# Block 1's norm one step ahead, a wider change of layers, four spare mix places, and p10's bank read twice by VectorE

## The chip, the cores and the metric

The kernel runs on one core of a Trainium2 chip. The metric is the device time of one execution in microseconds; a kernel's time is the median of several runs. The kernel before takes 858.69 us (three runs, 855.9 to 859.01).

## What is computed

A recurrent attention (four batches, eight heads, 768 steps, head size 48) is followed by two feed-forward layers on 3072 tokens, all in float32:

```python
# attention: state = w * state + k_t v_t^T ; y_t = r_t (state + u k_t v_t^T)
x = attn.reshape(3072, 384)
h = np.maximum(np.maximum(x @ w1, x @ w2), x @ w3)        # 384 -> 768
x = h @ w_out                                             # 768 -> 384
rms = np.sqrt(np.mean(x * x, axis=-1, keepdims=True) + 1e-06)
xn = x / rms * rms_g
g, val = xn @ w_gate, xn @ w_val                          # 384 -> 1536
out = (g / (1 + np.exp(-g)) * val) @ w_out2               # 1536 -> 384
```

## The kernel before

The order of work on each engine is written out by hand; semaphores alone tie the engines together. Every product of float32 numbers is made of three matmuls: each operand is split into a high part (rounded, made by ScalarE) and a low part (the rest, a subtraction of two SBUF operands, made by VectorE or GpSimd), and hi x hi, hi x lo and lo x hi are added in PSUM.

**Layer 1** goes in seven groups of tokens (SIZES, 256 to 512 tokens). A group has six steps f; a step has four parts on TensorE: w1, w2, w3 (nine matmuls each, three banks) and "out", the projection of the step before (nine). ScalarE copies w1's bank (copy_w1), VectorE takes the maxima with w2's and w3's banks, ScalarE makes the high part of h (hidden_hi), VectorE the low part (hidden_lo). The attention runs in slots between these parts, all but the last group. In the last group the slots are empty, and each engine's `tail` function does the norm of the 512-token blocks there: squares (ScalarE), their sums (GpSimd, add_squares), the high and low part of the sum (sum_high on ScalarE, sum_low on VectorE into ssh and ssl), two matmuls with ones (mean_square on TensorE, placed by MEANS), the root (ScalarE), reciprocal and normalise (VectorE). Block 5 is normed in layer 2's first two half units, since its tokens are the last.

**Layer 2** works on three slabs s of two blocks each. A fast matrix product replaces the 18 block products of 2 x 3 by 3 x 3 blocks with 15 "mixes" (p1 to p15): for each, a sum or difference of token blocks (GpSimd, token_sum; t0, t1, t2 and p4b are intermediate sums) is split into high (high_tokens, ScalarE) and low (low_tokens, VectorE) parts, which lie in "places" (homes). Each slab has eight half units n (24 in all), four pairs of a gate and a value half. A half unit does all 15 mixes on TensorE, three matmuls each (mixed_product), in the order OPENING (n = 0, 1; three banks X, Y, Z) or STEADY (two banks X, Y); a mix waits until the bank's former content is taken. ScalarE copies some banks out (snapshot), VectorE combines the others with them (read), so that six results a, b, c, d, e, g stand at the end. For c and d, p10's bank is copied by ScalarE to a tile h; VectorE subtracts with h for d (L1597) and GpSimd for c (make_t6, L673). In an odd half unit the gate results have gone through silu, and GpSimd multiplies the two (product), ScalarE and GpSimd split the products (product_high, product_low), and TensorE projects them (project2, nine per half unit from n = 2, 18 at the end), placed between the mixes by FILL. So a half unit from n = 2 on has 24 triples of matmuls.

The mixes of the next slab are made in the last two half units of a slab (i = 6, 7) and the first of the next (i = 0), by the tables HI_AT and LO_AT; a place is free once the old slab's last product that reads it is done, and two spare places let the first two be made early. The mixes of slab 0 are made in the last group's `tail`. Weights of half unit n come by SP's queue (load_mix) two half units ahead, once p9 of n - 2 is done.

Line numbers: token_sum L619 to L667 (t2 at L656), make_t6 L673, product L680, product_low L688, matmuls of layer 1 L792 to L794, mean_square L850, mixed_product L920 to L922, sum_high L1118, root L1122, product_high L1228, snapshot L1246 on (p15 L1254, p6 L1258, p1 L1262, p3 L1268, p10 L1272, p7 L1276), sum_low L1514, normalise L1527, low_tokens L1541, read L1580 on (p2 L1582, p1 L1585, p5 L1588, p8 L1591, p12 L1594, p10 L1597, p14 L1600, p13 L1604, p11 L1607, p4 L1610, p9 L1613).

Of the kernel before, what the change touches and what calls it, by code (L numbers as in the profile page):

```python
# [22 lines left out]
F32 = mybir.dt.float32  # L23
F32R = mybir.dt.float32r
# [58 lines left out]
MEANS = {(1, "w2"): 0, (2, "w2"): 1, (3, "w2"): 2, (4, "w2"): 3, (5, "w2"): 4}  # L83
# [17 lines left out]
STEADY = ("p15", "p6", "p2", "p1", "p5", "p3", "p8", "p12", "p10", "p7", "p14", "p13", "p11", "p4", "p9")  # L101
# [3 lines left out]
FILL = {"p15": 1, "p2": 1, "p5": 1, "p8": 1, "p10": 1, "p14": 1, "p11": 1, "p4": 2}  # L105
# [6 lines left out]
RESULTS = (("e", 0, 1, "p8"), ("d", 2, 1, "p10"), ("b", 1, 1, "p13"), ("c", 2, 0, "p11"), ("g", 1, 0, "p4"), ("a", 0, 0, "p9"))  # L112
# [51 lines left out]
def summed(s, op):  # L164
# [4 lines left out]
HI_AT = {6: {"p10": (0,), "p13": (1,)},  # L169
         7: {"p15": (2,), "p2": (3,), "p5": (4,), "p8": (5,), "p12": (6,), "p14": (7,), "p13": (8,)},  # L170
         0: {"p15": (9, 10), "p2": (11,), "p3": (12,), "p8": (13,), "p10": (14,)}}
LO_AT = {6: {"p7": (0,), "p4": (1,)},
         7: {"p6": (2,), "p5": (3,), "p3": (4,), "p12": (5,), "p7": (6,), "p13": (7,), "p4": (8,)},
         0: {"p15": (9,), "p6": (10,), "p5": (11,), "p3": (12,), "p12": (13,), "p7": (14,)}}


def mixes_at(table, n, name):

    s, i = divmod(n, HALF)
    if i not in table or name not in table[i] or (s == 0 if i == 0 else s + 1 == NS):  # L180
        return []
# [21 lines left out]
def build(nc, rT, kT, r, k, v, w, u, uc, wA, gv, wo, gamma, outT):  # L203
    ctx = ExitStack()
    with ctx:
# [1491 lines left out]
```

## Time and profile before

| | us |
|---|---|
| median of three runs | 858.69 |
| the profiled execution | 857.0 |
| its span, first to last instruction | 855.3 |
| TensorE busy | 811.9 |
| GpSimd busy | 504.5 |
| VectorE busy | 487.6 |
| ScalarE busy | 390.5 |
| mean granted clock of TensorE | 0.984 |

The profiled execution is one more run beside the three. Times inside it are microseconds from its first instruction. PE is TensorE, PEld its weight loads, DVE VectorE, ACT ScalarE, POOL GpSimd. A row of a timeline has start, duration, engine, line, operation, output <- inputs, shape and count, and in brackets how long the engine stood idle before it and what ended that. Matmuls are pipelined: the distance of two starts, not the duration, is what one costs. PEclk is the granted clock as a share of 2.4 GHz.

### The profile page before, as it was taken

Reading aid. Unit: us, or ns where it says so; the run is one execution under the profiler, and the core shown is the slowest. Engines: PE = TensorE matmul, PEld = TensorE weight load, DVE = VectorE, ACT = ScalarE, POOL = GpSimd, SP = SyncE. Lnnn points to the kernel's source line nnn. Section 1 sums busy time; section 2 is a strip of 40 time slices with the busy share of each in tenths; the row PEclk is TensorE's granted clock in tenths of the full one; section 3 lists DMA queues with packets and bytes.
Section 4 is the critical chain, followed back from the end, with each engine's and each line's share of the span. In section 5 each row is a group of like instructions: output and inputs, shape, how many; then the busy total and the mean of one; then the engine's idle time right before and its main releaser. Section 6 shows DMA issues by size and latency. Waiting matters only on the chain. (4 is left out here: it accounts for less than half of the span.)

```text
span 855.3 us, 13855 instructions
## 1 busy us (share of the span) xinstructions
PE 811.9 (95%) x5076; PEld 652.7 (76%) x5076; DVE 487.6 (57%) x797; ACT 390.5 (46%) x836; POOL 504.5 (59%) x431
## 2 busy tenths in 40 slices
PE   8999999999999999998779999889999988999998
PEld 6799877777877877886557777667878756788786
DVE  5776554554554444377756755775674585444441
ACT  3755444444444443544665343444533444443342
POOL 4625476486476464237364767876375795645646
PEclk8999999999999999999789999999999999999999
DMA  8824444544544541340062322224423322343401
GB/s 257 265 68 126 124 145 138 178 156 130 175 155 132 172 146 37 112 185 1 1 221 108 114 111 95 94 96 177 166 94 113 150 96 75 121 167 106 171 1 74
DMA packets 55428, 108.05 MB, mean 126 GB/s; under 512 B 4897, under 2 KB 40801, under 8 KB 55361
## 3 DMA queue, kind: packets, MB, share of 16 engines
q1 hardware_dynamic: 48352, 86.68, 29.9%
q10 hardware_dynamic: 7008, 20.50, 6.5%
q8 instruction: 40, 0.66, 0.3%
q14 instruction: 28, 0.22, 0.1%
HBM read 85.53 MB, written 20.45 MB: 124 GB/s over the span
## 5 line engine op out<-in xcount | busy, mean ns | idle before, releaser
L920 PE MATMUL h_b<-XRh,Wh 128*128 128x512 f32 x232 | 95.3, 411 | 20.4 <-DVE hB L1600 7.3
L792 PE MATMUL h_b<-xh,Wh 128*128 128x512 f32 (+1 forms) x246 | 92.2, 375 | 0.1
L921 PE MATMUL h_b<-XRl,Wh 128*128 128x512 f32 x232 | 91.3, 394 | 0.0
L922 PE MATMUL h_b<-XRh,Wl 128*128 128x512 f32 x232 | 91.1, 393 | 0.0
L793 PE MATMUL h_b<-xl,Wh 128*128 128x512 f32 (+1 forms) x246 | 89.2, 362 | 0.0
L794 PE MATMUL h_b<-xh,Wl 128*128 128x512 f32 (+1 forms) x246 | 88.7, 361 | 0.0
L688 POOL TENSOR_TENSOR hl<-x,hh 128x512 fp32r<-128x512 f32 x48 | 63.4, 1322 | 31.1 <-ACT hh L1228 30.9
L920 PEld LDWEIGHTS h_b<-XRh,Wh 128*128 128x128 f32 x232 | 43.9, 189 | 44.5 <-DVE XRl L1541 8.0
L1357 DVE COPY_PREDICATED A<-mask,at_b 128x512 f32<-128x512 uint32 x46 | 34.2, 743 | 70.4 <-issue 49.1
L1002 ACT ACTIVATE A<-ident,cur 128x128 f32<-128x128 f32 x192 | 61.2, 392 | 17.6 <-DVE cur L1341 16.7
L541 POOL TENSOR_TENSOR rd<-rbuf,PR 112x256 f32<-112x256 f32 x47 | 41.4, 882 | 43.2 <-PE at_b L786 32.0
L920 PE MATMUL h_b<-xh,Wh 128*128 128x512 f32 x118 | 47.1, 399 | 10.6 <-issue 8.9
L680 POOL TENSOR_TENSOR x<-x,hA 128x512 f32<-128x512 f32 x24 | 31.9, 1330 | 37.9 <-DVE x L1591 37.9
L792 PEld LDWEIGHTS h_b<-xh,Wh 128*128 128x128 f32 x246 | 46.3, 188 | 9.0 <-issue 1.1
L980 ACT CAST hh<-hB 128x512 fp32r<-128x512 f32 (+1 forms) x41 | 23.0, 560 | 65.6 <-DVE hB L1390 65.6
L588 POOL TENSOR_TENSOR x<-x,whi 128x768 fp32r<-128x768 f32 (+2 forms) x24 | 42.2, 1787 | 17.2 <-ACT whi L1055 17.1
L794 PEld LDWEIGHTS h_b<-xh,Wl 128*128 128x128 f32 x246 | 46.4, 189 | 7.5
L922 PEld LDWEIGHTS h_b<-XRh,Wl 128*128 128x128 f32 x232 | 44.0, 190 | 9.5
L793 PEld LDWEIGHTS h_b<-xl,Wh 128*128 128x128 f32 x246 | 46.4, 189 | 6.3
L921 PEld LDWEIGHTS h_b<-XRl,Wh 128*128 128x128 f32 x232 | 44.0, 190 | 7.7
L792 PE MATMUL y_b<-hh,Wh 128*128 128x512 f32 (+1 forms) x130 | 48.7, 374 | 0.0
L793 PE MATMUL y_b<-hl,Wh 128*128 128x512 f32 (+1 forms) x130 | 48.6, 374 | 0.0
(283 smaller groups left out, 2227.2 us busy)
## 6 DMA issues: line engine op xcount, KB each, us to landing
Wh<-mix_hi_dram SPq DMA_DIRECT2D x24, 960.0 KB, 4.7
Wl<-mix_lo_dram SPq DMA_DIRECT2D x24, 960.0 KB, 6.8
mix_hi_dram<-whi ACTq DMA_DIRECT2D x8, 960.0 KB, 4.5
kbuf<-in_kT SPq DMA_DIRECT2D x24, 256.0 KB, 3.8
rbuf<-in_rT SPq DMA_DIRECT2D x24, 256.0 KB, 4.8
knbuf<-in_k SPq DMA_DIRECT2D x24, 192.0 KB, 2.6
vbuf<-in_v SPq DMA_DIRECT2D x24, 192.0 KB, 4.9
x<-in_wA SPq DMA_DIRECT2D x6, 768.0 KB, 7.8
```

The source lines that it names most:

```text
L541: nc.gpsimd.tensor_tensor(rd[0:R, q % 3], rbuf[0:R, q // 2 % RING, own(q), :], PR[0:R, own(q), :], ALU.mult).then_inc(r_prepped, 1)
L588: last = nc.gpsimd.tensor_tensor(part.bitcast(F32R), part, whi[:, at:at + part.shape[1]].bitcast(F32), ALU.subtract)
L680: nc.gpsimd.tensor_tensor(tile(n, letter), tile(n, letter), tile(n - 1, letter), ALU.mult).then_inc(prod_ready, 1)
L688: nc.gpsimd.tensor_tensor(slots_l[k % 3], tile(2 * u + 1, RESULTS[j][0]), slots_h[k % 3].bitcast(F32), ALU.subtract).then_inc(prod_lo, 1)
L792: nc.tensor.matmul(bank[:, 0:n], hi, xhi, start=first, stop=False)
L793: nc.tensor.matmul(bank[:, 0:n], hi, xlo, start=False, stop=False)
L794: return nc.tensor.matmul(bank[:, 0:n], lo, xhi, start=False, stop=last)
L920: nc.tensor.matmul(bank, hi, xhi, start=name in HEADS_OF_CHAINS, stop=False, skip_group_check=True)
L921: nc.tensor.matmul(bank, hi, xlo, start=False, stop=False, skip_group_check=True)
L922: nc.tensor.matmul(bank, lo, xhi, start=False, stop=True, skip_group_check=True).then_inc(done[name], 1)
L1002: last = nc.scalar.mul(A[:, q % 3, half, e, :], ident[:], cur[:, c % 2, h:h + 1])
L1357: nc.vector.copy_predicated(A[:, q % 3], mask[:, None, None].bitcast(U32).broadcast_to([P, 2, DUO, C]), bank[:, :, 0:DUO * C].rearrange("s ...
```

## The change

- Front: TensorE does the scores of q 4 before group 0 instead of behind group 0's first part.
- Last group: block 1 is squared, summed and rooted one step ahead, so that normalise(0) and normalise(1) stand in steps 1 and 2 (before 2 and 3); mean squares 0 and 1 stand behind step 0's "out" and step 1's w2. Low mixes of slab 0: eight in the `tail` (before 14), seven in half unit 0; high mixes twelve and three.
- Half unit 1: sum_squares, sum_low, mean square and root of block 5 stand earlier; ScalarE's root follows p7 instead of the whole half unit.
- p10's bank isn't copied: VectorE reads it twice, for d and for c; make_t6 and tile h go. p13 stands before p14 and p4 before p11 in STEADY, results g before c, and FILL moves the projections behind the other bank's mixes.
- Four spare places (before two), in the room of ssh, ssl and two blocks of rms; GpSimd waits for the last mean square before it writes there. HI_AT, LO_AT and GpSimd's order of sums at the slab boundaries change.

```diff
-MEANS = {(1, "w2"): 0, (2, "w2"): 1, (3, "w2"): 2, (4, "w2"): 3, (5, "w2"): 4}
+MEANS = {(0, "out"): 0, (1, "w2"): 1, (3, "w2"): 2, (4, "w2"): 3, (5, "w2"): 4}
-STEADY = ("p15", "p6", "p2", "p1", "p5", "p3", "p8", "p12", "p10", "p7", "p14", "p13", "p11", "p4", "p9")
+STEADY = ("p15", "p6", "p2", "p1", "p5", "p3", "p8", "p12", "p10", "p7", "p13", "p14", "p4", "p11", "p9")
-FILL = {"p15": 1, "p2": 1, "p5": 1, "p8": 1, "p10": 1, "p14": 1, "p11": 1, "p4": 2}
+FILL = {"p6": 1, "p1": 1, "p3": 1, "p12": 1, "p7": 2, "p14": 1, "p11": 1, "p9": 1}
-    spots, spare = [dict(zip(OPENING, range(15)))], [15, 16]
+    spots, spare = [dict(zip(OPENING, range(15)))], [15, 16, 17, 18]
-        spare = old[-2:]
+        spare = old[-4:]
-HI_AT = {6: {"p10": (0,), "p13": (1,)},
-         7: {"p15": (2,), "p2": (3,), "p5": (4,), "p8": (5,), "p12": (6,), "p14": (7,), "p13": (8,)},
-         0: {"p15": (9, 10), "p2": (11,), "p3": (12,), "p8": (13,), "p10": (14,)}}
-LO_AT = {6: {"p7": (0,), "p4": (1,)},
-         7: {"p6": (2,), "p5": (3,), "p3": (4,), "p12": (5,), "p7": (6,), "p13": (7,), "p4": (8,)},
-         0: {"p15": (9,), "p6": (10,), "p5": (11,), "p3": (12,), "p12": (13,), "p7": (14,)}}
+HI_AT = {6: {"p12": (0, 1), "p11": (2, 3)},
+         7: {"p2": (4,), "p8": (5, 6), "p13": (7, 8)},
+         0: {"p15": (9,), "p6": (10,), "p3": (11,), "p12": (12,), "p7": (13, 14)}}
+LO_AT = {6: {"p7": (0, 1)},
+         7: {"p15": (2, 3), "p3": (4,), "p7": (5, 6)},
+         0: {"p15": (7, 8, 9), "p3": (10,), "p7": (11, 12), "p13": (13,), "p14": (14,)}}
+FIRST_HI = {"p15": (12, 13), "p3": (14,)}
+FIRST_LO = {"p15": (8, 9), "p1": (10,), "p12": (11,), "p10": (12,), "p7": (13,), "p8": (14,)}
...
-            def make_t6(n):
-                pool.wait_ge(taken["p10"], n + 1)
-                pool.wait_ge(t4_ready, n + 1)
-                nc.gpsimd.tensor_tensor(tile(n, "c"), tile(n, "c"), tile(n, "h"), ALU.subtract).then_inc(t6_ready, 1)
...
+            scores(Q0, at_b)
             for g in range(NG):
                 group(g)
...
-                    if n == 1 and name == "p4":
+                    if n == 1 and name == "p7":
                         mean_square(NG2 - 1)
...
                 if name == "p10":
                     dve.wait_ge(taken["p5"], n + 1)
-                    nc.vector.tensor_tensor(d, tile(n, "h"), d, ALU.subtract).then_inc(c32_ready, 1)
+                    nc.vector.tensor_tensor(d, bank, d, ALU.subtract).then_inc(c32_ready, 1)
+                    dve.wait_ge(t4_ready, n + 1)
+                    nc.vector.tensor_tensor(c, c, bank, ALU.subtract).then_inc(taken[name], 1)
...
             def tail(f, part):
                 if part == "w2":
-                    if f in (2, 3):
-                        reciprocal_rms(f - 2)
+                    if f == 1:
+                        sum_low(1)
+                    if f in (1, 2):
+                        reciprocal_rms(f - 1)
+                    if f == 4:
+                        low_tokens(0, ORDERS[0][2])
                     if f == 5:
-                        for name in ORDERS[0][5:8]:
-                            low_tokens(0, name)
+                        low_tokens(0, ORDERS[0][5])
```

## Rows read from the trace of the kernel before

**Rows 1.** The page's first part: busy us, share of the span, instructions.
```profile
PE 811.9 (95%) x5076; PEld 652.7 (76%) x5076; DVE 487.6 (57%) x797; ACT 390.5 (46%) x836; POOL 504.5 (59%) x431
```

**Rows 2.** Stretches: the idle one, then half units 0, 1, 2, 6, 7, 8, 10, 16.
```profile
core 0: us, PE busy (x) PEld busy (x) DVE busy (x) ACT busy (x) POOL busy (x), PEclk, DMA share, GB/s
401.88:410.97 9.09, 0.16 (x2) 0.03 (x1) 6.37 (x7) 2.77 (x6) 7.25 (x5) 0.73 0.00 0
410.97:426.58 15.61, 15.36 (x55) 11.89 (x56) 11.68 (x18) 11.45 (x21) 2.78 (x2) 0.83 0.00 1
426.58:440.33 13.75, 11.54 (x48) 8.56 (x47) 9.62 (x13) 8.89 (x17) 5.34 (x5) 1.00 0.57 200
440.33:463.22 22.89, 19.68 (x73) 15.42 (x72) 11.37 (x16) 11.34 (x18) 15.83 (x12) 0.85 0.24 87
...
514.68:533.14 18.46, 16.95 (x73) 13.36 (x72) 10.92 (x13) 7.97 (x14) 14.93 (x12) 1.00 0.28 107
533.14:554.42 21.28, 17.61 (x73) 13.13 (x72) 16.81 (x18) 10.59 (x19) 17.12 (x12) 1.00 0.25 94
554.42:575.20 20.78, 17.38 (x73) 13.20 (x72) 15.35 (x17) 9.90 (x18) 16.71 (x11) 1.00 0.25 95
...
591.79:608.55 16.76, 16.64 (x74) 13.44 (x72) 10.93 (x15) 8.21 (x15) 9.58 (x8) 1.00 0.32 118
...
699.66:722.02 22.36, 19.01 (x73) 14.35 (x72) 15.37 (x17) 9.90 (x18) 16.70 (x11) 0.92 0.24 89
```

**Rows 3.** TensorE's timeline: a run of 36 matmuls, and half unit 0's first.
```profile
371.96 0.39 PE L792 MATMUL h2y_b<-xh,Wh 128*128 128x512 f32 x1
...
379.89 0.39 PE L794 MATMUL h_b<-xh,Wl 128*128 128x512 f32 x1
...
410.97 0.77 PE L920 MATMUL h_b<-xh,Wh 128*128 128x512 f32 x1 [8.93 <-issue]
```

**Rows 4.** VectorE's timeline in the last group of layer 1.
```profile
358.35 0.69 DVE L1395 TENSOR_TENSOR hl<-hB,hh 128x512 fp32r<-128x512 f32 x1 [0.69 <-ACT hh L980]
...
366.96 1.75 DVE L1395 TENSOR_TENSOR hl<-hB,hh 128x512 fp32r<-128x512 f32 x1 [0.69 <-ACT hh L980]
...
386.71 2.07 DVE L1527 SCALAR_TENSOR_TENSOR x<-x,gcol,rms 128x512 f32<-128x512 f32 x3
...
408.52 1.75 DVE L1541 TENSOR_TENSOR XRl<-x,XRh 128x512 fp32r<-128x512 f32 x1
410.19 0.68 DVE L1390 TENSOR_TENSOR hB<-h2y_b,hB 128x512 f32<-128x512 f32 x1
```

**Rows 5.** GpSimd's timeline: the sum t2 of slab 0.
```profile
402.18 1.56 POOL L656 TENSOR_TENSOR xt<-x 128x512 f32<-128x512 f32 x1 [1.32 <-DVE XRl L1541]
```

**Rows 6.** TensorE's timeline in half unit 2: first projection, p2, a later matmul.
```profile
444.40 0.77 PE L792 MATMUL h2y_b<-hh,Wh 128*128 128x512 f32 x1 [3.21 <-ACT rms L1122]
...
447.10 0.63 PE L920 MATMUL h_b<-XRh,Wh 128*128 128x512 f32 x1
...
450.49 0.40 PE L922 MATMUL h_b<-XRh,Wl 128*128 128x512 f32 x1
```

**Rows 7.** VectorE's timeline in half unit 6: p10, two low mixes, p14.
```profile
524.75 1.78 DVE L1597 TENSOR_TENSOR xraw<-xraw 128x512 f32<-128x512 f32 x1 [0.61 <-ACT xraw L1272]
526.46 1.77 DVE L1541 TENSOR_TENSOR xl<-xl_sum,xh 128x512 fp32r<-128x512 f32 x1
528.16 0.67 DVE L1600 TENSOR_TENSOR hB<-hB,h_b 128x512 f32<-128x512 f32 x1
...
531.90 0.73 DVE L1541 TENSOR_TENSOR xl<-xl_sum,xh 128x512 fp32r<-128x512 f32 x1
```

**Rows 8.** GpSimd's timeline in half unit 6: make_t6.
```profile
525.94 1.75 POOL L673 TENSOR_TENSOR hB<-hB,xraw 128x512 f32<-128x512 f32 x1
```

**Rows 9.** TensorE's timeline at the start of layer 1: first hidden part, scores.
```profile
24.87 1.53 PE L804 MATMUL h_b<-xraw,x 128*128 128x256 f32 x6 [1.73 <-DMA xraw<-p]
26.33 0.67 PE L755 MATMUL at_b<-rd,kd 48*64 48x128 f32 x16
```

**Rows 10.** TensorE's timeline near the end: a projection that waits.
```profile
843.73 0.50 PE L792 MATMUL h2y_b<-Wh 128*128 128x512 f32 x1 [0.97 <-POOL Wl L688]
```

More of the change, by code:

```diff
@@ L693, in _ @@
                 add_squares(b, 1)
-            token_sum(0, "p15")
-            token_sum(0, "p6")
+            for op in SUM_OPS[0][:4]:
+                token_sum(0, op)
             add_squares(4, 0)
             add_squares(4, 1)
-            for op in SUM_OPS[0][2:]:
+            for op in SUM_OPS[0][4:]:
                 token_sum(0, op)
@@ L726, in _ @@
                     product(n, 0)
-                    make_t6(n)
                     if i == 7 and s + 1 < NS:
-                        token_sum(s + 1, "p12")
+                        for op in ("t2", "p12"):
+                            token_sum(s + 1, op)
                     product(n, 1)
@@ L732, in _ @@
                     product(n, 2)
-                    if i == 7 and s + 1 < NS:
-                        token_sum(s + 1, "p14")
                     product_low(u, 1)
@@ L863, in group @@
                             project(g - 1, F1 - 1)
-                        if g == 0 and (f, part) == (0, "w1"):
-                            scores(Q0, at_b)
                         if (f, part) in work:
@@ L1096, in group @@
                     slot_work(f, "out")
+                    if tail is not None:
+                        tail(f, "w3")
                     if f == 0 and g > 0:
@@ L1191, in tail @@
                             square(0, c)
+                        for c in range(KC):
+                            square(1, c)
                     if f in (1, 2, 3):
@@ L1194, in tail @@
                             square(f + 1, c)
+                    if f == 1:
+                        root(0)
                     if f == 4:
[L1196 removed]
+                        for name in ORDERS[0][3:5]:
                             high_tokens(0, name)
                     if f == 5:
[L1199 removed]
+                        for name in ORDERS[0][8:10]:
                             high_tokens(0, name)
[L1201 to L1202 removed]
+                if part == "w3":
+                    if f == 0:
+                        act.wait_ge(gv_stored, 64 * HALF)
+                        sum_high(0)
+                if part == "out":
+                    if f == 0:
+                        sum_high(1)
+                    if f in (2, 3, 4):
                         sum_high(f)
[L1204 to L1207 removed]
+                    if f == 1:
+                        root(1)
+                    if f > 2:
                         root(f - 1)
+                    if f == 3:
+                        for name in ORDERS[0][:3]:
+                            high_tokens(0, name)
                     if f == 4:
[L1210 removed]
+                        for name in ORDERS[0][5:8]:
                             high_tokens(0, name)
                     if f == 5:
[L1213 removed]
+                        load_silu()
+                        for name in ORDERS[0][10:12]:
                             high_tokens(0, name)
[L1215 removed]
             group(NG - 1, tail)
@@ L1284, in _ @@
                         high_tokens(*mix)
-                    if n == 0 and name == "p15":
-                        high_tokens(0, "p9")
                     if n % 2 == 0:
@@ L1320, in _ @@
                         keep_x2(NG - 1)
-                if n == 1:
-                    root(NG2 - 1)
-                    load_silu()
+                    if n == 1 and name == "p7":
+                        root(NG2 - 1)
+                        load_silu()
             for j in range(2, 6):
```

110 lines of the change are left out of this document (49 added, 61 removed).

## The prediction

> **What bounds the kernel.** I read the page's first part, then stretches cut at the first matmul of each of layer 2's 24 half units, then the timelines of the stretches that lose time. TensorE is busy 95% of the span [rows 1]; no other engine is over 59%. 36 matmuls in a row, 371.96 to 379.89, start 0.227 us apart [rows 3], so a half unit from 2 on, 72 matmuls, needs 16.3 us. The reader is to see in [rows 2] how much more each takes. Before half unit 0 TensorE idles 9.1 us. Half units 0, 1 and 2 (54, 47 and 72 matmuls, least times 12.2, 10.7 and 16.3) take 15.6, 13.8 and 22.9, which loses 3.4, 3.1 and 6.6. The first slab boundary (half units 6, 7, 8: 18.5, 21.3, 20.8) loses 2.1, 5.0 and 4.5, sum 11.6; the second (14, 15, 16) repeats the first two within 0.05 us, and half unit 16 takes 22.4, sum 13.1. An undisturbed even half unit such as 10 loses 0.4. So 22.2 us lie at the change of layers and 24.7 at the two boundaries; the change can win hardly anywhere else.
>
> What ends each wait: half unit 0 starts just after VectorE's last maximum, which stood behind low mixes of 1.75 us [rows 3, 4]. Those waited for GpSimd's t2, itself held until VectorE had made p2's low mix [rows 5]. In half unit 2 the first layer-2 projection waits for block 5's root, and the matmuls after it start 0.42 apart (eight in the 3.4 us to 450.49), the 1.2 GHz level [rows 6]. At the boundaries a low mix, both operands in SBUF, takes 1.77 us where GpSimd works and 0.73 where it doesn't, and p10's subtraction, fed by ScalarE's copy, likewise 1.78; a read with a bank among its operands takes 0.67 there [rows 7].
>
> **The change, part by part.**
> Front: the scores of q 4 move ahead of group 0. TensorE idles 1.73 us there for a transfer, and the scores take 0.6 to 0.67 [rows 9]. They fit into that wait: -0.6; at worst 0, if their own inputs come late.
>
> Last group of layer 1: block 1's squares, sums and root move one step ahead. Two mean squares now come where TensorE has no other work queued. The first waits for ssl 0. Its three links are the high copy on ScalarE (about 0.6, ready near 358.9), then block 0's low part of h and ssl, both SBUF-only, and GpSimd now adds block 1's squares at that moment; so each takes the 1.75 of the row under GpSimd [rows 4] instead of 0.69. That low part started at 358.35; TensorE is there about 0.5 later, after nine matmuls. I get ssl 0 at 361.5: +2.7, at least +0.8. The second stands directly behind the w2 product, and VectorE must first do the maximum and ssl 1 (0.69 + 0.69, to 1.75): +2.3, at least +1.5. In return normalise(1) ends near 385.8 instead of 388.8 [rows 4], and POOL's sums start 3 us sooner. p2's low mix now stands behind h's low part and ssl 4 of step 4 and ends near 400.9; t2 starts at 401.0, not 402.2 [rows 5]; p12's high and low mix follow, and the last maximum ends near 409.2 (before 410.87 [rows 4]). TensorE is free at 407.0, so it idles 2.3 us instead of 9.1, and I take it that the clock stays up.
>
> Half unit 0: the mixes p7 on (seven low, three high) move into it. ScalarE does h's high part, the root, a table load and two high mixes before it copies p15's bank (413.0). VectorE has 12 reads (p10's bank twice) and five low mixes behind p2's read at 415.2: 17 x 0.65 = 11 us, so its last read ends at 427.2, as before. TensorE's gain of 4 us is used up here; half unit 1 starts at 426.3, before 426.6 [rows 2].
>
> Half unit 1: make_t6, the copy h and the SBUF-only subtraction go, and sum_squares and sum_low come sooner. VectorE's reads chain without a wait: half unit 2 starts at 438.8 instead of 440.3 [rows 2]. The mean square comes after p7, and the root follows the first product on ScalarE: ready at 440.0. The projection that needs it goes after p6, at 440.4, where it was 444.4 [rows 6]. ScalarE still loads the silu table and copies p15's bank, so p2 starts at 442.8; before, 447.1 [rows 6]. That is -4.3, and the eight slow matmuls from 447.1 to 450.5 cost 3.4 instead of 1.8: -1.6. Less 0.3 for short waits: -5.6 for the change of layers. Ends: +1 (the gap drops the clock once more, 13 matmuls x 0.2 = 2.6, and all mixes are contended) and -13 (both mean squares at their least and mixes at 0.7).
>
> Steady half units: GpSimd loses 1.75 us of t6 per half unit [rows 8], ScalarE 0.6; VectorE gains one read of 0.67. In the new order every bank has again two matmul slots, 1.36 us, between its matmul and the next that writes it, enough for a read of 0.67 and two semaphores. p10's bank, read twice, has four. I count no new stall. Of the 3.8 us that half units outside the boundaries lose to p1's addition and p5's read, half should go, since GpSimd is idle then: -1.9, from 0 to -3.4.
>
> By the Trainium skill, VectorE: DVE Perf Modes, section "The TRN2 errata", a PSUM source costs 62 cycles of 0.96 GHz more than an SBUF one; the two new bank reads would then cost 0.13 us more per half unit, and over five VectorE-bound ones the sum would shrink by 0.7. The rows give no such difference.
>
> Boundaries: low mixes go from 2, 7, 6 to 2, 5, 8 over the three half units; reads from 33 to 36, and the three contended subtractions (1.78) become bank reads. VectorE's work by the rows: 36 x 0.66 + 15 x 1.55 (GpSimd busy 81% there [rows 2]) + 2.5 for p1 = 49.6, against 50.9 before and 49.4 of TensorE. Worked slot by slot, half unit 6 still loses 1.7 (two low mixes ahead of p13's read), 7 loses 3.3 (ScalarE waits at p2 for p5's sum, then two low mixes before p13), 8 loses 2.7 (three low mixes ahead of p2's read): 7.7 of 11.6 and 13.1: -3.9 and -5.4. The spare places let the first four sums start without waiting for old ones. Ends: 0 and -14 for both.
>
> End: TensorE waits 0.97 for GpSimd's last low products, which run back to back behind t6 [rows 10]; without its 1.8 us -1.0.
>
> Moved DMAs: none. SP's order is unchanged; its loads wait for p9, which moves with the rest. ScalarE's wait for the mix stores comes 1 us sooner than the old one, and they were issued in the group before.
>
> Sum: -0.6 - 5.6 - 1.9 - 9.3 - 1.0 = -18.4. The profiled execution took 857.0 (span 855.3 and 1.7 around it): 838.6. The median of the runs, 858.69, stands 1.7 above it: 840.3 us.
>
> **Rivals.**
> A, the change of layers gives nothing: mean-square stalls and seven deferred mixes eat what the shorter gap wins. For it: my own count loses 4 of 8 us in half unit 0. Against: the root comes 4 us sooner whatever happens there. 846.
> B, the boundaries give nothing: VectorE is bound there before and after, and eight low mixes now stand in half unit 8. For it: 49.6 is over TensorE's 49.4. Against: GpSimd loses 5 us in three half units. 850.
> C, the better end: GpSimd's lighter load removes most contention, boundaries lose 4 each and the two stalls are at their least: 830.
> D, slower: TensorE's clock stays low through half units 0 to 2. One idle stretch is replaced by many short ones there. In the rows it fell in half unit 2 after 3.2 us of waiting and recovered by 450.5 [rows 6]; a mean of 0.92 stands in half unit 16 with shorter waits, while half unit 7 with as much idle kept 1.00 [rows 2]. Their 173 matmuls take 73 us at 0.42, where the forecast gives the three half units 50 (39 of them matmuls): +23, so 863 where all are slow. It decides from some 150 slow matmuls on: below, the 10 idle microseconds and the other gains cover it.
> The Trainium skill, TensorE: Matmul & The Clock Gate, section "A second HAM failure mode: psum-queue depth-cycling", tells of short idles between groups that cycle PSUM banks and swing the clock; by that rule D would be the outcome. The trace agrees only for half unit 16; half unit 1 with 2.2 us of idle kept 1.00.
> E, the change does what it says, but each stall is replaced by an equal one (new order, new waits): 857 to 860.
>
> **How the numbers follow.** Forecast (834 to 846) 0.50; C 0.12; A 0.14; B 0.12; E 0.07; D 0.05. The range 829 to 852 takes in forecast, A, B and most of C and leaves out E, D and the best of C. A measurement of this kernel tells some 0.5%, 4.3 us, from no change: faster (under 854.4) is forecast, A, B and C, 0.88; same 0.07; slower 0.05.
>
> **What would show it.** Right: the idle before the first layer-2 matmul shrinks to 2 to 3 us; two waits of 1 to 3 us appear in the last group at the mean squares; half unit 2 has a granted clock of 1.00; half units 7 and 8 take about 19.5; GpSimd's busy time falls by some 40 us; p10's two reads take 0.69 each. Wrong: granted clock under 0.9 in half units 0 to 2; half units 6 to 8 together at 60 us or more; waits on p14's, p13's or p4's reads in undisturbed half units such as 10; or a wait for the scores at the front.

## The result, and the profile after

The changed kernel takes 833.73 us (median of four runs, 832.68 to 836.13), the kernel before 858.66 beside it. The medians lie 24.9 us apart. The ratio, taken of the means of the runs, is 0.972, interval 0.9691 to 0.9749: 2.8% are gone. The profiled execution took 833.62, its span is 831.9. The forecast was 840.3, from 829 to 852.

The first part of the page after, against [rows 1]:

```profile
PE 804.4 (97%) x5076; PEld 650.3 (78%) x5076; DVE 487.1 (59%) x821; ACT 374.1 (45%) x812; POOL 461.1 (55%) x407
```

GpSimd lost 43.4 us and 24 instructions, the t6 subtractions. VectorE has 24 more reads and the same busy time. TensorE has as many matmuls as before and is busy 7.5 us less, with a mean granted clock of 0.994 instead of 0.984.

The view of stretches after, half units 0, 1, 2, 4, 6, 7, 8 and 10, columns as in [rows 2]:

```profile
410.04:427.06 17.02, 14.35 (x55) 9.54 (x56) 12.98 (x21) 11.12 (x20) 1.32 (x1) 1.00 0.00 1
427.06:439.63 12.57, 11.60 (x49) 8.49 (x47) 9.70 (x15) 9.11 (x17) 5.17 (x5) 1.00 0.62 219
439.63:459.84 20.21, 17.51 (x73) 13.21 (x72) 12.19 (x17) 9.79 (x17) 13.30 (x10) 1.00 0.29 101
476.21:492.75 16.54, 16.54 (x74) 13.44 (x72) 12.92 (x17) 6.80 (x12) 9.07 (x7) 1.00 0.38 122
509.12:526.20 17.08, 16.87 (x73) 13.36 (x72) 10.85 (x15) 8.18 (x15) 13.86 (x11) 1.00 0.30 115
526.20:544.19 17.99, 16.93 (x74) 13.34 (x72) 12.00 (x18) 8.76 (x16) 12.63 (x10) 1.00 0.30 111
544.19:564.48 20.29, 17.66 (x73) 13.12 (x72) 17.05 (x21) 9.18 (x17) 14.33 (x10) 1.00 0.26 97
580.88:597.22 16.34, 16.34 (x74) 13.52 (x73) 11.55 (x17) 7.52 (x14) 6.34 (x6) 1.00 0.33 122
```

One row of before was not shown yet, half unit 4, the same view:

```profile
479.82:498.10 18.28, 17.27 (x74) 13.28 (x73) 13.44 (x15) 7.48 (x13) 12.28 (x9) 1.00 0.29 108
```

Cut at the first matmul of each half unit, the 23.4 us between the two spans lie here: all up to half unit 3 won 3.4 (its start moved from 463.22 to 459.84), 0.1 of it before the last group of layer 1 (its first matmul moved from 350.65 to 350.54); the boundaries 5.2 (half units 6 to 8) and 6.7 (14 to 16); half units 4 and 12 1.7 each; the other steady ones 3.2 together; the last 1.5. Half unit 10 went from 16.76 [rows 2] to 16.34.

TensorE's timeline after: the two new mean squares, the first and last matmul of a slow stretch, the first of half unit 0, and two waits in half unit 2 (against [rows 3, 6]):

```profile
361.27 0.50 PE L849 MATMUL at_b<-tail_r,onesr 128*128 128x512 f32 x1 [2.41 <-DVE tail_r L1520]
...
368.20 0.50 PE L849 MATMUL at_b<-tail_r,onesr 128*128 128x512 f32 x1 [2.10 <-DVE tail_r L1520]
...
369.71 0.63 PE L792 MATMUL h2y_b<-xl,Wh 128*128 128x512 f32 x1
...
372.69 0.58 PE L793 MATMUL h2y_b<-hh,Wl 128*128 128x512 f32 x1
...
410.04 0.47 PE L918 MATMUL h_b<-xh,Wh 128*128 128x512 f32 x1 [1.37 <-issue]
...
443.30 0.50 PE L918 MATMUL h_b<-XRh,Wh 128*128 128x512 f32 x1 [1.06 <-ACT xraw L1266]
...
447.47 0.50 PE L918 MATMUL h_b<-XRh,Wh 128*128 128x512 f32 x1 [1.51 <-DVE hB L1590]
```

The idle of 8.93 before half unit 0 [rows 3] is 1.37. The two waits of layer 1's last group and eight matmuls at 0.43 us each behind the second (369.71 to 373.11), where the others take 0.23, are the price. In half unit 2 the wait for the root is gone; p2 starts at 443.30 instead of 447.10 [rows 6], but the second wait, for VectorE's read of p2, is new. VectorE's timeline after, that read, then two low mixes and p2's read in half unit 8:

```profile
446.72 0.69 DVE L1590 TENSOR_TENSOR hB<-h_b,xraw 128x512 f32<-128x512 f32 x1 [4.53 <-POOL x L682]
...
545.40 1.78 DVE L1547 TENSOR_TENSOR XRl<-x,XRh 128x512 fp32r<-128x512 f32 x1
547.11 1.77 DVE L1547 TENSOR_TENSOR xl<-x,xh 128x512 fp32r<-128x512 f32 x1
548.80 0.68 DVE L1590 TENSOR_TENSOR hB<-h_b,xraw 128x512 f32<-128x512 f32 x1
```

GpSimd's timeline after at the same two places:

```profile
442.84 1.28 POOL L690 TENSOR_TENSOR hl<-x,hh 128x512 fp32r<-128x512 f32 x1 [1.00 <-ACT hh L1240]
444.07 2.51 POOL L682 TENSOR_TENSOR x<-x,hB 128x512 f32<-128x512 f32 x2
...
544.88 3.45 POOL L682 TENSOR_TENSOR x<-x,hB 128x512 f32<-128x512 f32 x2
548.29 1.72 POOL L682 TENSOR_TENSOR vx<-vx,xraw 128x512 f32<-128x512 f32 x1
```

The reader is to see two things. In half unit 2 the read of p2 waits 4.53 us for GpSimd's product (it is to write the tile that c's product is read from), and GpSimd had waited 1.00 for ScalarE's high part. In half unit 8 the contention of [rows 7] is still there: VectorE's low mix with both operands in SBUF takes 1.77, GpSimd's product 1.73 (3.45 for two) instead of 1.26 (2.51 for two), while a read with a bank takes 0.68 at the same moment. The Trainium skill, SBUF — State Buffer, section "Who interferes with whom", says that a VectorE instruction with two SBUF inputs contends with a GpSimd instruction that reads SBUF, and one with at most one SBUF input, outside its 2-port modes, does not. The rows agree.

### The profile page after: what moved, and what is told of

It reads as the page before. It is cut to its first block, busy times and chain, and to the rows that moved or that the text cites. A ratio compares the mean times of both kernels' runs of the same rounds, so it can differ in the third digit from the quotient of the medians.

```text
span 831.9 us, 13780 instructions
## 1 busy us (share of the span) xinstructions
PE 804.4 (97%) x5076; PEld 650.3 (78%) x5076; DVE 487.1 (59%) x821; ACT 374.1 (45%) x812; POOL 461.1 (55%) x407
## 4 chain that ended last, share of the span: by engine, by line
PE 74%; POOL 11%; issue 7%; DVE 4%; ACT 2%; DMA 1%; SPq 1%; POOLq 0%; DVEq 0%; ACTq 0%
PE h_b L918 6%; PE h_b L920 6%; PE h_b L919 6%; PE h_b L791 6%; PE h_b L792 5%; PE h_b L793 5%; PE h2y_b L791 5%; PE h2y_b L792 5%; PE h2y_b L793 5%; PE y_b L791 3%; PE y_b L792 3%; PE y_b L793 3%; PE at_b L777 3%; PE at_b L754 3%; POOL x L682 3%
## 5 line engine op out<-in xcount | busy, mean ns | idle before, releaser
L918 PE MATMUL h_b<-XRh,Wh 128*128 128x512 f32 x200 | 79.9, 399 | 8.6 <-ACT hB L1284 2.4
L920 PE MATMUL h_b<-XRh,Wl 128*128 128x512 f32 x200 | 78.0, 390 | 0.0
L919 PE MATMUL h_b<-XRl,Wh 128*128 128x512 f32 x200 | 77.9, 390 | 0.0
L918 PEld LDWEIGHTS h_b<-XRh,Wh 128*128 128x128 f32 x200 | 37.5, 187 | 24.1 <-DVE XRl L1547 6.7
L793 PE MATMUL y_b<-hh,Wl 128*128 128x512 f32 (+1 forms) x130 | 48.2, 371 | 0.0
L1393 DVE TENSOR_TENSOR hB<-h_b,hA 128x512 f32<-128x512 f32 (+1 forms) x42 | 25.7, 611 | 37.4 <-PE h_b L793 29.9
```

The costliest lines, as they stand in the source:

```text
L793: return nc.tensor.matmul(bank[:, 0:n], lo, xhi, start=False, stop=last)
L918: nc.tensor.matmul(bank, hi, xhi, start=name in HEADS_OF_CHAINS, stop=False, skip_group_check=True)
L919: nc.tensor.matmul(bank, hi, xlo, start=False, stop=False, skip_group_check=True)
L920: nc.tensor.matmul(bank, lo, xhi, start=False, stop=True, skip_group_check=True).then_inc(done[name], 1)
```

## The experiments

Each kernel ran beside the kernel before on the same chip; ratios are to it. Half units are distances of first matmuls in the profiled execution; 16.34 is a half unit without a wait. Between runs the way to the last group of layer 1 differs by up to 3.4 us without any edit there: TensorE's last matmul before its first wait for a mean square starts at 357.69, 358.48, 359.59, 359.73 or 361.09 in five kernels with the same code up to it. So half units are compared by their own lengths, and longer stretches from the last group's first matmul.

| kernel | median | ratio | 0 | 1 | 2 | 4 | 9 | 10 | 6 to 8 |
|---|---|---|---|---|---|---|---|---|---|
| before | 858.66 | | 15.61 | 13.75 | 22.89 | 18.27 | 16.59 | 16.76 | 60.52 |
| changed | 833.73 | 0.972 | 17.02 | 12.57 | 20.21 | 16.54 | 16.39 | 16.34 | 55.37 |
| t6 back | 850.67 | 0.9937 | 16.74 | 13.61 | 20.69 | 16.79 | 16.36 | 16.80 | 61.68 |
| old order | 847.95 | 0.9896 | 17.02 | 12.60 | 19.32 | 17.57 | 16.91 | 16.90 | 57.98 |
| old tables | 839.27 | 0.9784 | 17.04 | 12.61 | 20.23 | 16.53 | 16.37 | 16.34 | 58.95 |
| old last group | 832.81 | 0.9725 | 16.41 | 12.59 | 20.21 | 16.55 | 16.36 | 16.33 | 55.41 |
| late root | 833.17 | 0.9717 | 17.02 | 13.16 | 19.39 | 16.54 | 16.36 | 16.33 | 55.34 |
| later mean squares | 828.68 | 0.9674 | 17.46 | 12.62 | 20.23 | 16.54 | 16.36 | 16.33 | 55.41 |
| + three moves | 826.39 | 0.9643 | 17.60 | 12.58 | 19.22 | 16.58 | 16.37 | 16.33 | 54.20 |
| + two moves | 821.41 | 0.9593 | 17.15 | 12.63 | 17.90 | 16.54 | 16.39 | 16.38 | 54.24 |
| + mixes spread | 821.16 | 0.9584 | 17.16 | 12.59 | 17.93 | 16.54 | 16.36 | 16.33 | 54.07 |
| + mixes sooner | 820.73 | 0.9579 | 17.16 | 12.62 | 17.91 | 16.55 | 16.36 | 16.33 | 53.93 |

**GpSimd's t6 put back.** ScalarE copies p10's bank to h again, and GpSimd makes t6 (in an even half unit behind product_low 3, in an odd one behind product 0); all else stays changed.

```diff
-                    nc.vector.tensor_tensor(d, bank, d, ALU.subtract).then_inc(c32_ready, 1)
-                    dve.wait_ge(t4_ready, n + 1)
-                    nc.vector.tensor_tensor(c, c, bank, ALU.subtract).then_inc(taken[name], 1)
+                    nc.vector.tensor_tensor(d, tile(n, "h"), d, ALU.subtract).then_inc(c32_ready, 1)
...
```

> The changed kernel, but p10 goes again through ScalarE's copy and GpSimd subtracts it from t4 (the t6 step of before); order, tables, spare places and last group stay changed. Theory T (GpSimd's t6, by holding VectorE's SBUF-only steps, cost most of what was won in the steady part): half units 4 and 12 go back from 16.55 to about 18.2, the other steady ones lose 3 together, the two boundaries lose 5 of the 11.9 won, the end 1.5; some 845 to 848 us. Rival O (the new order, the tables and the spare places won it): half units 4 and 12 stay at 16.6 to 16.8, boundaries keep 9 or more of 11.9; 835 to 839 us.

Measured: 850.67, ratio 0.9937 (0.9916 to 0.9957). More than T thought, and split otherwise. Half units 4 and 12 stay at 16.8, as rival O said; the other steady ones stay at 16.36 where odd and go back to 16.8 where even. The boundaries lose 6.3 each, in sum all that they had won; up to 1.6 of each 6.3 are eight matmuls at a fallen clock (0.93 in half unit 8). Stretches of this kernel, half units 4, 6, 7, 8:

```profile
477.09:493.88 16.79, 16.69 (x74) 13.44 (x72) 13.80 (x16) 7.50 (x13) 12.76 (x9) 1.00 0.37 120
510.24:529.09 18.85, 16.99 (x74) 13.36 (x73) 11.99 (x14) 9.14 (x16) 16.87 (x13) 1.00 0.27 104
529.09:548.21 19.12, 16.93 (x73) 13.34 (x72) 12.51 (x17) 9.36 (x17) 13.14 (x10) 1.00 0.28 104
548.21:571.91 23.70, 19.22 (x73) 14.27 (x72) 17.39 (x20) 9.76 (x18) 17.61 (x12) 0.93 0.22 83
```

In half unit 6 GpSimd is busy 16.87 us of 18.85, and VectorE's two low mixes take 1.73 each there; its timeline:

```profile
521.42 3.46 DVE L1560 TENSOR_TENSOR xl<-xl_sum,xh 128x512 fp32r<-128x512 f32 x2
```

So the t6 step carries the boundaries, but something else carries half units 4 and 12. The run puts back three things at once (GpSimd's subtraction, ScalarE's copy, and VectorE's subtraction of two SBUF operands, which waited 1.31 for that copy just ahead of the two low mixes); how much of the loss is GpSimd's load alone isn't shown.

**The old order.** Old STEADY, FILL and RESULTS; p10's bank is read twice, t6 stays away, tables adapted by one swap.

```diff
-STEADY = (..., "p7", "p13", "p14", "p4", "p11", "p9")
+STEADY = (..., "p7", "p14", "p13", "p11", "p4", "p9")
-FILL = {"p6": 1, "p1": 1, "p3": 1, "p12": 1, "p7": 2, "p14": 1, "p11": 1, "p9": 1}
+FILL = {"p15": 1, "p2": 1, "p5": 1, "p8": 1, "p10": 1, "p14": 1, "p11": 1, "p4": 2}
...
```

> The changed kernel with the old order of the mixed products, the old places of the projections among them and the old order of the results; p10's bank is still read twice and t6 stays away. Theory F (the places of the projections carry half units 4 and 12 and the odd half units, as the run with t6 put back says): half units 4 and 12 near 18, odd steady ones 16.58 or more (two products between p10 and the next user of its bank, 1.36 us, against two reads of 0.69 and their semaphores), even ones 16.6; 838 to 842 us. Rival T (only t6's removal counts): steady half units stay at 16.35 to 16.55, 833 to 835 us.

Measured: 847.95, ratio 0.9896 (0.9864 to 0.9927), more than theory F's range. Every steady half unit loses 0.5 to 0.6, half units 4 and 12 lose 1.0. TensorE's timeline in half unit 10, p7's last matmul and p14's first two:

```profile
598.12 0.39 PE L920 MATMUL h_b<-xh,Wl 128*128 128x512 f32 x1
598.53 0.50 PE L918 MATMUL h_b<-XRh,Wh 128*128 128x512 f32 x1
598.87 0.39 PE L919 MATMUL h_b<-XRl,Wh 128*128 128x512 f32 x1
```

VectorE's two reads of p10's bank:

```profile
597.19 0.69 DVE L1605 TENSOR_TENSOR xraw<-h_b,xraw 128x512 f32<-128x512 f32 x1
597.80 0.68 DVE L1607 TENSOR_TENSOR hB<-hB,h_b 128x512 f32<-128x512 f32 x1
```

The second read ends at 598.48, and p14, which takes the same bank, starts at 598.53, 0.18 late and with 0.11 more for its first matmul. A second such stall lies at p8, behind p5's read, in the same half unit. In half unit 4, where VectorE also normalises, the longer stall is at p5: its bank is read by p2's read, which stands behind two normalise steps. TensorE's row, then VectorE's two:

```profile
483.37 0.50 PE L918 MATMUL h_b<-XRh,Wh 128*128 128x512 f32 x1 [0.60 <-DVE hB L1590]
```

```profile
479.33 3.38 DVE L1533 SCALAR_TENSOR_TENSOR x<-x,gcol,tail_f 128x512 f32<-128x512 f32 x2
482.63 0.68 DVE L1590 TENSOR_TENSOR hB<-h_b,xraw 128x512 f32<-128x512 f32 x1
```

The kernel before had three such stalls there, at p5, p8 and p11. The new order sets a projection behind p1, so that p5 and p8 come later after p1's copy and addition, which stand ahead of p5's read, and two projections behind p7. The read that replaced t6 thus costs TensorE nothing in the new order and 0.3 in the old one. Without the new order the whole change wins 1.0%, without t6's removal 0.6%, with both 2.8%. The kernel that lacks both but has the other parts was not run, nor were the order of mixes, FILL and the order of results put back one by one, so the share of each, and how far the two need each other, stays open.

**The old tables.** Two spare places and the old half units for mixes and sums (p13 and p14 swapped as the new order wants).

```diff
-    spots, spare = [dict(zip(OPENING, range(15)))], [15, 16, 17, 18]
+    spots, spare = [dict(zip(OPENING, range(15)))], [15, 16]
-        spare = old[-4:]
+        spare = old[-2:]
...
```

> The changed kernel with two spare places instead of four, and with the half units at which mixes and GpSimd's sums are made as before; t6 stays away. The run with t6 put back lost all that the boundaries had won although it kept the new tables, so: Theory P (tables and spare places pay, but only where t6 is gone): half units 6 to 8 take 58 to 60 (changed kernel 55.4, before 60.5), 838 to 842 us. Rival T (t6 alone carries the boundaries, the tables nothing): half units 6 to 8 take 55 to 56, 833 to 835 us.

Measured: 839.27, ratio 0.9784 (0.9741 to 0.9827): theory P. Half units 6 to 8 take 16.59, 20.25 and 22.11; the last ran at a granted clock of 0.92, with eight slow matmuls (1.6). The tables are worth 3.6 per boundary with t6 gone, up to 1.6 of it by way of the clock. With t6 back, the new tables left half units 6 to 8 at 61.68, before 60.52; what they are worth there by themselves no run shows, since the order had changed too.

**The old last group.** Mean squares, squares, roots, sums and mixes of layer 1's last group as before; half unit 1 stays changed.

```diff
-MEANS = {(0, "out"): 0, (1, "w2"): 1, (3, "w2"): 2, (4, "w2"): 3, (5, "w2"): 4}
+MEANS = {(1, "w2"): 0, (2, "w2"): 1, (3, "w2"): 2, (4, "w2"): 3, (5, "w2"): 4}
-FIRST_HI = {"p15": (12, 13), "p3": (14,)}
-FIRST_LO = {"p15": (8, 9), "p1": (10,), "p12": (11,), "p10": (12,), "p7": (13,), "p8": (14,)}
+FIRST_HI, FIRST_LO = {"p15": (14,)}, {"p15": (14,)}
...
```

> The changed kernel, but the last group of layer 1 (mean squares, squares, roots, sums, and all mixes but p9 made before half unit 0) as before; half unit 1 keeps its early last norm. Theory N (moving the norm ahead won nothing itself: the two waits at the mean squares and the mixes put into half unit 0 use it up; the win at the change of layers is the early root in half unit 1): half unit 0 starts near 411, half unit 1 near 426.5, half unit 2 within 0.8 of 439.6; 832.5 to 834.5 us. Rival G (it won by itself): half unit 2 starts at 441 or later, 835 to 837 us.

Measured: 832.81, ratio 0.9725 (0.9707 to 0.9744): theory N. Stretches, the idle one and half unit 0:

```profile
401.38:410.70 9.32, 0.39 (x3) 0.04 (x1) 6.61 (x7) 2.77 (x6) 7.24 (x5) 0.75 0.00 0
410.70:427.10 16.40, 15.77 (x54) 11.88 (x55) 12.22 (x19) 11.38 (x21) 1.52 (x1) 0.83 0.01 1
```

The idle 9.3 us and the low clock behind them (0.83) are back, and it costs nothing: half unit 1 starts at 427.10, in the changed kernel at 427.06, from the last group's first matmul 76.7 and 76.5 us. In these executions moving the norm ahead bought nothing by itself. The next kernel shows why: its last group is the changed one, but no matmul is slow there, and its half unit 1 starts 74.9 after the last group's first matmul. So the move wins 1.8 where the clock stays up, and the eight slow matmuls take 1.6 of it.

**The late root.** Half unit 1's last norm where it was before.

```diff
-                    if n == 1 and name == "p7":
+                    if n == 1 and name == "p4":
                         mean_square(NG2 - 1)
...
-                    if n == 1 and name == "p7":
-                        root(NG2 - 1)
-                        load_silu()
+                if n == 1:
+                    root(NG2 - 1)
+                    load_silu()
...
```

> The changed kernel with half unit 1's last norm where it was before: mean square after p4, root and table load after the half unit's last copy. Theory R (the early root carries the win of half unit 2): the first projection of half unit 2 waits about 3 us again, half unit 2 takes 22.3 to 23 (changed kernel 20.2), 835.5 to 837.5 us. Rival L (the wait in half unit 2 is set by GpSimd's late products and VectorE, not by the root): half unit 2 stays at 20.2 to 20.8, 833 to 834.5 us.

Measured: 833.17, ratio 0.9717 (0.9677 to 0.9757): theory R falls. Half unit 1 is 0.6 longer than in the changed kernel and half unit 2 0.8 shorter, in sum 32.6 against 32.8. TensorE's timeline in half unit 2, the first projection and p2:

```profile
442.57 0.47 PE L791 MATMUL h2y_b<-hh,Wh 128*128 128x512 f32 x1 [0.93 <-ACT tail_f L1122]
...
444.36 0.50 PE L918 MATMUL h_b<-XRh,Wh 128*128 128x512 f32 x1 [0.86 <-ACT xraw L1266]
```

The root is waited for, 0.93 instead of 3.21 [rows 6], at the full clock. Of the 2.3 between them the projection's place accounts for 1.0 (it stands behind p6 now, behind p15 before), and the root, which starts 1.9 instead of 3.1 after the half unit does, for 1.2; p2's read comes at 445.99, 6.3 us after the half unit's start, against 7.1 in the changed kernel. In the changed kernel the early root and the table load stand on ScalarE ahead of the high part that GpSimd's next low product needs, so GpSimd's products, and with them p2's read, come later.

**Later mean squares.** The first two are put behind one more product each.

```diff
-MEANS = {(0, "out"): 0, (1, "w2"): 1, (3, "w2"): 2, (4, "w2"): 3, (5, "w2"): 4}
+MEANS = {(1, "w1"): 0, (1, "w3"): 1, (3, "w2"): 2, (4, "w2"): 3, (5, "w2"): 4}
```

> The changed kernel with the first two mean squares on TensorE each put behind one more product (9 matmuls, 2.0 us later in TensorE's order). Theory M (TensorE's waits there, 2.41 and 2.10 us, and the slow matmuls behind them, 1.3, are lost for good): the waits fall under 0.5, no slow matmuls behind them, half unit 0 starts near 405.5, and 828 to 830 us. Rival C (VectorE's and GpSimd's chain of sums and mixes sets when half unit 0 starts and ends): the idle before half unit 0 grows by what the waits lose, half unit 1 starts at 426 to 427, 832.5 to 834 us.

Measured: 828.68, ratio 0.9674 (0.9651 to 0.9697): theory M. TensorE's timeline, the two mean squares:

```profile
361.08 0.50 PE L849 MATMUL at_b<-tail_r,onesr 128*128 128x512 f32 x1 [0.41 <-DVE tail_r L1520]
...
365.77 0.39 PE L849 MATMUL at_b<-tail_r,onesr 128*128 128x512 f32 x1
```

Waits of 2.41 and 2.10 became 0.41 and 0; half unit 0 starts at 404.86, 5.2 sooner (5.0 from the last group's first matmul), and keeps nearly all of it. Some 1.6 of this is the slow matmuls behind the second wait, which are not there in every execution (last section). Half unit 0 itself is 17.46 long instead of 17.02: TensorE now idles 2.43 before it, and the clock falls there:

```profile
404.86:422.32 17.46, 15.37 (x55) 10.84 (x56) 12.98 (x21) 11.23 (x20) 1.34 (x1) 0.91 0.00 1
```

So the chain on VectorE and GpSimd did come sooner with TensorE.

**Three moves more.** The silu table is loaded behind p3's copy of half unit 2; GpSimd's low part of wo in half unit 1 stands behind product 4; ScalarE's mix for p5 stands behind p1's copy.

```diff
-         7: {"p2": (4,), "p8": (5, 6), "p13": (7, 8)},
+         7: {"p1": (4,), "p8": (5, 6), "p13": (7, 8)},
...
-                        load_silu()
+                    if n == 2 and name == "p3":
+                        load_silu()
...
```

> The run with the later mean squares, and three more moves: the silu table is loaded in half unit 2 after p3's copy instead of between the root and p15's copy; GpSimd's second low part of wo comes behind the product that VectorE waits for in half unit 2; in the boundaries' second half unit ScalarE copies p1's bank before it waits for p5's sum. Theory W (each of these waits sits alone on the path: 1.46 and 1.92 in half unit 2, 1.26 at each boundary): half unit 2 takes 17.5 to 18.5, half units 7 and 15 near 17, 823 to 825.5 us. Rival C (VectorE is the bound there and gives each back within the next products): 827 to 829 us.

Measured: 826.39, ratio 0.9643 (0.9601 to 0.9686), between the two. Half unit 7 is 16.83, so the 1.26 was ScalarE's order, as W said. Half unit 2 won only 1.0: p2 no longer waits (1.07 in the run before), but TensorE's wait for p2's read, which waits for GpSimd's product, grew from 1.52 to 1.75.

**Two moves more.** ScalarE's mixes p12, p5, p10 go behind the last copy of a w1 product, VectorE's low mix of p12 behind the last maximum, and GpSimd's second low product of half unit 1 behind product 4.

```diff
-                    product_low(u, 1)
+                    if n > 1:
+                        product_low(u, 1)
                     product(n, 3)
                     product(n, 4)
                     if n == 1:
+                        product_low(u, 1)
                         low_out(n)
...
```

> The run with the three further moves, and two more at the change of layers: ScalarE copies the last w1 product before it waits for p12's sum, and VectorE makes p12's low mix after the last maximum instead of before it; GpSimd makes its second low product of half unit 1 after the product whose place half unit 2's p2 is written to. Theory W (the idle before half unit 0, 2.80, is ScalarE's wait of 4.02 for p12's sum, passed on; the 2.15 in half unit 2 is GpSimd's chain of seven operations after p8's read): half unit 0 starts near 403, half unit 2 takes 17.8 to 18.3, 822.5 to 824.5 us. Rival C (VectorE's reads and low mixes set the end of half unit 0, so an earlier start is used up inside it): half unit 0 grows by what it starts earlier, only half unit 2 wins, 825 to 826 us.

Measured: 821.41, ratio 0.9593 (0.9573 to 0.9614), better than W. ScalarE's timeline of the run before this, two mixes that wait for p12's sum and the copy behind them:

```profile
400.06 1.14 ACT L1153 CAST XRh<-XRl_sum 128x512 fp32r<-128x512 f32 x2 [4.02 <-POOL XRl_sum L667]
...
401.63 0.58 ACT L975 COPY hA<-h_b 128x512 f32<-128x512 f32 x1
```

and of this one, where the copy no longer waits for that sum:

```profile
396.29 0.59 ACT L977 COPY hA<-h_b 128x512 f32<-128x512 f32 x1 [0.20 <-PE h_b L797]
```

TensorE goes into half unit 0 without an idle stretch, and half unit 2 takes 17.90.

**Mixes spread**, in most places one low mix behind a read where two or three stood, and p4's high mix behind p7's copy (in the third half unit):

```diff
-LO_AT = {6: {"p7": (0, 1)},
-         7: {"p15": (2, 3), "p3": (4,), "p7": (5, 6)},
-         0: {"p15": (7, 8, 9), "p3": (10,), "p7": (11, 12), "p13": (13,), "p14": (14,)}}
+LO_AT = {6: {"p12": (0,), "p7": (1,)},
+         7: {"p15": (2, 3), "p3": (4,), "p12": (5,), "p7": (6,)},
+         0: {"p15": (7, 8), "p1": (9,), "p3": (10,), "p7": (11,), "p13": (12,), "p14": (13,), "p4": (14,)}}
...
```

> The same with VectorE's low mixes of the boundaries spread, one behind a read instead of two or three, and p4's high mix behind ScalarE's copy of p7's bank. Theory S (a low mix between two reads costs TensorE only what it exceeds the gap to the next read by, so spreading wins most of the third half unit's 4.0): half units 8 and 16 take 17.5 to 18.5, half units 6 and 7 16.5 to 16.8; 4 to 6 us less than the run without it. Rival V (VectorE has no room left in the three half units, what one wins the next loses): the sum of half units 6 to 8 stays over 53.5 (54.2 before this), under 1.5 us less.

Measured: 821.16, ratio 0.9584 (0.9562 to 0.9605): rival V's outcome. Its stretches, half units 6, 7, 8:

```profile
499.47:516.04 16.57, 16.57 (x73) 13.43 (x72) 10.45 (x15) 8.35 (x15) 13.87 (x11) 1.00 0.31 119
516.04:532.40 16.36, 16.36 (x74) 13.51 (x72) 12.13 (x18) 8.87 (x16) 12.72 (x10) 1.00 0.32 122
532.40:553.54 21.14, 17.78 (x74) 13.11 (x72) 17.96 (x21) 9.19 (x17) 14.82 (x11) 1.00 0.24 93
```

The first two lose 0.2 us at most; the third gives back most of what they won (0.8 of 1.0), with VectorE busy 17.96 of 21.14.

**Mixes sooner**, the first two sums and mixes in half unit 5:

```diff
+HI_AT = {5: {"p4": (0, 1)}, 6: {"p7": (2, 3)},
+LO_AT = {5: {"p11": (0,), "p9": (1,)}, 6: {"p13": (2,), "p9": (3,)},
...
```

> The spread version with the mixes started one half unit sooner: GpSimd's first two sums and the first two mixes move into half unit 5 (13), where the norm has ended, so that the boundary's low mixes are 2, 2, 4 and 7 over half units 5 to 8. Theory V (VectorE, with GpSimd's share of its lock, has no room left in three half units, and a fourth gives it): half units 5 to 8 take 68 to 69 (70.4 without it, 65.4 at best), 816.5 to 819 us. Rival P (what is left in half unit 8 is the order of the waits there: GpSimd's late product before p2's read, ScalarE's mixes before p6's copy): half units 5 to 8 stay over 69.7, 820 us or more.

Measured: 820.73, ratio 0.9579 (0.9565 to 0.9593): rival P. Half unit 8 falls to 19.39, but half unit 6 rises to 18.18. GpSimd's timeline in half unit 6, two products behind the sums that now stand before them:

```profile
501.34 2.98 POOL L682 TENSOR_TENSOR x<-x,hB 128x512 f32<-128x512 f32 x2
```

and VectorE's read of p2 that waits for them:

```profile
504.45 0.69 DVE L1592 TENSOR_TENSOR hB<-h_b,xraw 128x512 f32<-128x512 f32 x1 [2.53 <-POOL x L682]
```

TensorE waits 0.62 for that read, at p5, and 0.38 at p6 for VectorE's read of p9, which now stands behind a low mix. So VectorE's room is not the only limit: sums that stand ahead of GpSimd's products hold p2's read up in the half unit behind them. The last three versions overlap in their intervals; all of them beat both kernels.

## Why the prediction was right, and where it was wrong

The time came out 6.6 us under the forecast and inside its range. 5.0 of this are the steps, which gave 23.4 instead of 18.4. The other 1.6 are the distance from the profiled execution to the median: the forecast took over 1.7 from the kernel before, and here it is 0.1. The steps missed on both sides, 2.8 us too much in two of them and 7.8 too little in the others, so it is partly luck that the sum came as near as it did. In particular "the change can win hardly anywhere else" was wrong: 6.6 of the 23.4 lie in half units outside the change of layers and the boundaries.

**Front, -0.6: nothing.** The moved scores did fit into the wait for the transfer. But TensorE's next scores then waited for VectorE to place the moved ones, which needs ScalarE's diagonals:

```profile
29.20 0.67 PE L754 MATMUL at_b<-rd,kd 48*64 48x128 f32 x16 [0.80 <-DVE A L1363]
```

From the six matmuls ahead of layer 1 to these scores it is 8.3 us as before. The forecast's "if their own inputs come late" had the right bound; the inputs that came late were the next scores'. The 0.1 by which the last group began sooner is no sign of a win, since that way differs by 3.4 between executions of the same code.

**Change of layers, -5.6: -3.3 (3.4 less the front's 0.1).** Most steps up to half unit 2 came near: waits of 2.41 and 2.10 (forecast 2.7 and 2.3), t2 at 401.84 (401.0), half unit 0 of 17.02 (409.3 to 426.3 in the forecast), half unit 1 of 12.57 (12.5), the root ready at 440.74 (440.0). VectorE's chain in half unit 0, "17 x 0.65 = 11 us" from 415.2, ends at 426.2 and not at the 427.2 given; it ran from 415.83 to 427.94, with waits of 0.94 and 0.50 in it. "I take it that the clock stays up" held where it was said, before half unit 0: TensorE idles 1.37 there, and the granted clock is 1.00. With 2.43 of idle at the same place, in the run with later mean squares, it is 0.91. The fall came elsewhere, behind the second mean square, for which the sum had no term: eight matmuls at 0.43 cost 1.6. In half unit 2 "That is -4.3" came as -3.8, and the slow matmuls went; but "Less 0.3 for short waits" was too little. p2's read waited for GpSimd's product, and TensorE 1.51 for that read; the sum had followed only the root.

The late-root run shows that the root's new place wins nothing once the other parts stand. Its wait there is 0.93 against 3.21, and there are no slow matmuls behind it. Why the root itself came sooner no run separates; in the trace of before VectorE's subtraction of p10 and GpSimd's t6 stand ahead of that norm and of the products. Which part won the 3.3 also stays open. From the last group's first matmul to half unit 3 it is 112.6 us before and 109.3 in the changed kernel; with one part put back it is 109.5 (last group), 108.9 (t6) and 107.5 (root), the last two without the slow matmuls. No single part brings the loss back.

**Steady half units, -1.9: -3.2, and 4 and 12, nothing counted: -3.4.** The forecast named t6's load as the cause and gave the new order no gain. By the run with t6 back, t6 costs the even half units 0.4 (16.8) and the odd ones nothing (16.36). For half units 4 and 12 the order counts for more: 16.8 with t6 back, 17.6 with the old order, where all the others are at 16.9 too. The step "I count no new stall" was right, "two matmul slots ... enough for a read" too, and "p10's bank, read twice, has four" was the point on which the change hangs: in the old order the same two reads cost 0.3 at p14 alone.

**Boundaries, -3.9 and -5.4: -5.2 and -6.7.** Half units 6, 7, 8 lose 0.75, 1.65 and 3.95 against 16.34, 6.35 in all, where the slot count gave 1.7, 3.3 and 2.7, in all 7.7. Its places were right: the low mixes ahead of p13's read in half unit 6, ScalarE's wait for p5's sum in 7, three low mixes ahead of p2's read in 8. Missed was ScalarE's mix for p4 in half unit 8, which waits for GpSimd's sum and keeps p7's copy waiting, so that TensorE waits 1.21 for the copy. ScalarE's timeline, the mix and the copy:

```profile
556.13 0.62 ACT L1151 CAST XRh<-XRl_sum 128x512 fp32r<-128x512 f32 x1 [2.06 <-POOL XRl_sum L674]
...
557.18 0.58 ACT L1284 COPY hB<-h_b 128x512 f32<-128x512 f32 x1
```

The slot count sized the first two half units too high and the third too low. The sum of VectorE's work was wrong too: 49.6 us, against 50.9 before, where the views have it busy for 39.9 and 43.1 in these three half units (and three times 16.3 of TensorE is 49.0, not 49.4). So rival B's premise, that VectorE is bound over the boundary, does not hold; only in half unit 8 is it near that, busy 17.05 of 20.29.

**End, -1.0: -1.5.** The wait for GpSimd's last low products is gone.

**The rules.** By the Trainium skill, VectorE: DVE Perf Modes, section "The TRN2 errata", a PSUM source costs VectorE 62 cycles more than an SBUF one, by the prediction's estimate 0.7 of the sum. The runs show no such cost: p10's two reads take 0.69 and 0.68, an uncontended subtraction in SBUF 0.69 [rows 4]. Rival D did not come: half units 0 to 2 have a granted clock of 1.00. The single drop in the two layers is the one behind the second mean square, before half unit 0, and it was over after eight matmuls.

Of the signs given for being right, the two new waits, the clock, GpSimd's 43 us, and the sum of half units 7 and 8 (38.3, forecast 39) came, though as 18.0 and 20.3 and not 19.5 each. The idle before layer 2's first matmul, 1.37, is smaller than the 2 to 3 us named. One sign of being wrong came too, the wait for the scores at the front.

## What to carry to other kernels

When an operation moves to a busier engine, ask what the order gives the new reader: here the second read of a bank cost nothing in an order with four slots behind it and 0.3 us per half unit in one with two, and the change won 1.0% without the order, 0.6% without the removal, and 2.8% with both. When a wait is forecast to vanish, look for the next condition on the same path: in half unit 2 the wait for the root gave way to one for GpSimd's product. A wait that a move creates can be cured by one place in the waiting engine's order: two entries of MEANS moved half unit 1 4.5 us forward, slow matmuls included.

## What the runs showed of the hardware that was not expected

The clock's fall after the two waits is not fixed by the code before it. Five kernels, each profiled once and three of them on one chip (old tables, old order, late root), have TensorE's same two idle stretches in the last group, 2.79 or 2.80 and 2.46 to 2.48 from start to start. In two of them (t6 back, late root) no matmul is slow behind either; in two (changed, old order) the slow matmuls stand behind the second; in one (old tables) behind the first; the three on one chip have all three outcomes. The stretch behind the first wait in the old-tables kernel, and the one behind the second in the kernel with t6 back:

```profile
360.49:363.64 3.15, 3.15 (x7) 2.48 (x8) 0.00 (x0) 0.62 (x1) 0.00 (x0) 0.50 0.00 0
```

```profile
369.47:374.40 4.93, 4.93 (x22) 4.07 (x23) 4.15 (x3) 0.97 (x3) 1.09 (x1) 1.00 0.00 0
```

A granted clock of 0.50 is the 1.2 GHz level; it costs 1.4 to 1.6 us here (six to eight matmuls at 0.43 instead of 0.23, and a part of the next ones). A forecast of one execution can't tell which of the three it will be.
